# Attention bursts between expert matmuls: the two halves of each burst exchanged

### What is the reference?

```python
# attention: batch 4, 8 heads, 768 tokens, head size 48
for t in range(S):
    kt, vt, rt = (k[:, :, t], v[:, :, t], r[:, :, t])
    cur = np.einsum('bhd,bhe->bhde', u[None] * kt, vt)
    y[:, :, t] = np.einsum('bhd,bhde->bhe', rt, state + cur)
    state = w[None, :, :, None] * state + np.einsum('bhd,bhe->bhde', kt, vt)
# x: 3072 tokens x 384
h = (x @ w1) * (x @ w2) @ w3          # w1, w2: 384x1024, w3: 1024x1024
x = h @ w_out                         # 1024x384
h = x @ w_in                          # 384x2048
out = (h * np.cos(h)) @ w_out2        # 2048x384
```

### What does the change do?

In a burst the matmuls of r with the state and the k-v sums come first, and masked scores times v and the scores second. The accumulation flags follow (`apply` opens the bank, `inside` closes it). The waits for scaled k, scaled r and masked scores move to the middle. The semaphore that told of scores and sums is split in two, and VectorE adds the second state before it masks the scores.

```diff
         def scale_k_dims(n):
             dve.wait_ge(s_krT[n % 2], 16 * (n // 2 + 1))
             if n >= 2:
-                dve.wait_ge(s_x[0], n - 1)
-                dve.wait_ge(s_x[1], n - 1)
+                dve.wait_ge(s_sc[0], n - 1)
+                dve.wait_ge(s_sc[1], n - 1)
...
             new_state(n, 0)
             if (n + 1) % CH:
                 decay_second(n)
+            if n + 1 < NCH:
+                dve.wait_ge(s_x[1], n + 1)
+                new_state(n, 1)
             dve.wait_ge(s_halves, 4)
             dve.wait_ge(*diagonal_done(n))
-            dve.wait_ge(s_x[1], n + 1)
+            dve.wait_ge(s_sc[0], n + 1)
+            dve.wait_ge(s_sc[1], n + 1)
             mask_scores(n)
-            if n + 1 < NCH:
-                new_state(n, 1)
...
             def inside(sub, h):
                 return mm(outputs(sub, h), v_raw[half[sub], n % 3, h, :], scores[half[sub], n % 2, h, :],
-                          start=h == 0, stop=False, skip_group_check=True)
+                          start=False, stop=True, skip_group_check=True)
 
             def apply(sub, h):
                 return mm(outputs(sub, h), state[half[sub], n % 2, h, :], rT_sc[half[sub], n % 2, h, :],
-                          start=False, stop=True, skip_group_check=True)
+                          start=h == 0, stop=False, skip_group_check=True)
 
             if sums:
-                pe.wait_ge(s_kTs, m + 1)
-                pe.wait_ge(s_rTs, m + 1)
                 pe.wait_ge(s_ksc, m + 1)
                 pe.wait_ge(s_v[m % 3], 16 * (m // 3 + 1))
-                pe.wait_ge(s_A, m)
                 pe.wait_ge(s_S1, m)
                 pe.wait_ge(s_S0, m + 1)
             if outs:
-                pe.wait_ge(s_A, n + 1)
                 pe.wait_ge(s_S1, n + 1)
                 pe.wait_ge(s_S0, n + 1)
                 if n >= 1:
...
             for h in range(H):
                 for sub in range(2):
                     if outs:
-                        inside(sub, h)
-                    if sums:
-                        score(1 - sub, h)
-            for h in range(H):
-                for sub in range(2):
-                    if outs:
-                        ins = apply(sub, h)
-                        if h == H - 1:
-                            ins.then_inc(s_y, 1)
+                        apply(sub, h)
                     if sums:
                         ins = sum_kv(1 - sub, h)
                         if h == H - 1:
                             ins.then_inc(s_x[1 - sub], 1)
+            if sums:
+                pe.wait_ge(s_kTs, m + 1)
+                pe.wait_ge(s_rTs, m + 1)
+                pe.wait_ge(s_A, m)
+            if outs:
+                pe.wait_ge(s_A, n + 1)
+            for h in range(H):
+                for sub in range(2):
+                    if outs:
+                        ins = inside(sub, h)
+                        if h == H - 1:
+                            ins.then_inc(s_y, 1)
+                    if sums:
+                        ins = score(1 - sub, h)
+                        if h == H - 1:
+                            ins.then_inc(s_sc[1 - sub], 1)
```

More of the change, by code:

```diff
@@ L246, in build @@
     s_diag0, s_diag = sem("early_diagonal_set"), sem("diagonal_set")
-    s_x = [sem(f"scores_and_sums_done{i}") for i in range(2)]
+    s_x = [sem(f"sums_done{i}") for i in range(2)]
+    s_sc = [sem(f"scores_done{i}") for i in range(2)]
     s_y = sem("y_done")
@@ L941, in first_scores @@
             dve.wait_ge(*diagonal_done(0))
+            dve.wait_ge(s_sc[0], 1)
+            dve.wait_ge(s_sc[1], 1)
             mask_scores(0)
@@ L1184, in first_burst @@
                 for sub in range(2):
-                    mm(p_s[half[sub], h * SUB:(h + 1) * SUB], kT_sc[half[sub], 0, h, :], rT_sc[half[sub], 0, h, :],
-                       start=True, stop=True, skip_group_check=True)
+                    ins = mm(p_s[half[sub], h * SUB:(h + 1) * SUB], kT_sc[half[sub], 0, h, :], rT_sc[half[sub], 0, h, :],
+                             start=True, stop=True, skip_group_check=True)
+                    if h == H - 1:
+                        ins.then_inc(s_sc[sub], 1)
                     ins = mm(p_kv[dims[1 - sub], h * D:(h + 1) * D], k_sc[half[sub], 0, h, :], v_raw[half[sub], 0, h, :],
```

### What does the profiler show before the change?

One profiled execution on the slowest core, in us unless ns is written; L12 is line 12 of the kernel. 1 busy time (PEld: TensorE's weight loads), 2 busy tenths in 40 slices (PEclk: granted clock), 3 DMA queues, 4 the chain that ended last, 5 costly groups with the idle time before them and its releaser, 6 DMA issues.

```text
span 788.8 us, 15799 instructions
## 1 busy us (share of the span) xinstructions
PE 782.2 (99%) x6500; PEld 673.7 (85%) x6500; DVE 431.4 (55%) x640; ACT 376.9 (48%) x647; POOL 349.3 (44%) x278
## 2 busy tenths in 40 slices
PE   9999999999999999999999999999999999999998
PEld 6899999888998889998888888888888888888886
DVE  7997755543645433123388555546554554654553
ACT  4534222222222222223377667656665765665664
POOL 2647766555656553212134434334333442433432
PEclk9999999999999999999999999999999999999999
DMA  8765344342434321202121010000001001001001
GB/s 336 267 228 168 113 146 154 89 145 78 131 113 144 89 89 29 74 8 73 61 80 41 1 41 0 1 23 18 1 1 40 1 1 40 1 1 40 1 1 40
DMA packets 47594, 57.32 MB, mean 73 GB/s; under 512 B 21793, under 2 KB 34210, under 8 KB 47522
## 3 DMA queue, kind: packets, MB, share of 16 engines
q1 hardware_dynamic: 34898, 45.83, 18.0%
q10 hardware_dynamic: 12624, 10.49, 4.3%
HBM read 46.86 MB, written 9.44 MB: 71 GB/s over the span
## 4 chain that ended last, share of the span: by engine, by line
PE 92%; DMA 3%; DVE 2%; issue 1%; POOL 1%; SPq 0%; ACT 0%; ACTq 0%; DVEq 0%; POOLq 0%
PE p_h L1173 25%; PE p_acc L1173 13%; PE p_a L1173 12%; PE p_b L1173 12%; PE p_out L1395 8%; PE p_out L1391 8%; PE p_out L1392 8%; PE p_y L1213 2%; PE p_s L1197 2%; PE p_y L1209 2%; DMA w_raw<-in_moe_w3t 1%; DMA kr_raw<-in_kr_tokens 1%; PE p_kv L1201 1%; DMA stage_a<-in_moe_w_out 1%; DVE kT_sc L885 0%
## 5 line engine op out<-in xcount | busy, mean ns | idle before, releaser
L630 POOL TENSOR_TENSOR g_l<-g,g_h 128x512 fp32r<-128x512 f32 x96 | 149.9, 1562 | 241.5 <-ACT g_h L820 241.5
L494 POOL TENSOR_TENSOR g_l<-g,g_h 128x384 fp32r<-128x384 f32 (+1 forms) x56 | 70.4, 1257 | 132.5 <-ACT g_h L667 132.5
L1122 DVE TENSOR_TENSOR g<-angle,p_h 128x512 f32<-128x512 f32 x96 | 65.9, 686 | 109.2 <-ACT angle L829 109.2
L1391 PE MATMUL p_out<-g_h,wq_l 128*128 128x512 f32 x288 | 112.0, 389 | 0.0
L1392 PE MATMUL p_out<-g_h,wq_h 128*128 128x512 f32 x288 | 112.0, 389 | 0.0
L1173 PE MATMUL p_h<-y_h,wi_l 128*128 128x512 f32 x288 | 112.0, 389 | 0.0
L1173 PE MATMUL p_h<-y_l,wi_h 128*128 128x512 f32 x288 | 112.0, 389 | 0.0
L1173 PE MATMUL p_h<-y_h,wi_h 128*128 128x512 f32 x288 | 112.0, 389 | 0.0
L971 DVE TENSOR_TENSOR g<-g,p_b 128x384 f32<-128x384 f32 (+1 forms) x56 | 34.2, 610 | 113.3 <-PE p_b L1173 111.8
L820 ACT CAST g_h<-g 128x512 fp32r<-128x512 f32 x96 | 59.7, 622 | 67.4 <-PE p_out L1395 42.2
L662 ACT COPY g<-p_a 128x384 f32<-128x384 f32 (+1 forms) x56 | 29.5, 527 | 118.1 <-PE p_a L1173 114.7
(11 more groups left out here) (118 smaller groups left out, 1639.2 us busy)
## 6 DMA issues: line engine op xcount, KB each, us to landing
krT_raw<-in_kr_dims SPq DMA_DIRECT2D x24, 512.0 KB, 4.3
kr_raw<-in_kr_tokens SPq DMA_DIRECT2D x24, 384.0 KB, 4.9
v_raw<-in_v_tokens SPq DMA_DIRECT2D x24, 192.0 KB, 5.0
x_raw<-y_transposed SPq DMA_DIRECT2D x24, 192.0 KB, 2.5
out<-out_sb SPq DMA_DIRECT2D x17, 256.0 KB, 2.0
stage_b<-in_moe_w_in SPq DMA_DIRECT2D x8, 384.0 KB, 3.1
stage_b<-in_moe_w_out SPq DMA_DIRECT2D x8, 384.0 KB, 3.0
y_transposed<-yT ACTq DMA_DIRECT2D x24, 96.0 KB, 2.6
```

Of the source, the lines that this page charges most:

```text
L494: nc.gpsimd.tensor_tensor(g1_l[:, n % 2, cols], g1[:, n % 2, cols], g1_h[:, n % 2, cols].bitcast(F32), ALU.subtract).then_inc(s_gl, 1)
L630: nc.gpsimd.tensor_tensor(g2_l[:, par, :], g2[:, par, :], g2_h[:, par, :].bitcast(F32), ALU.subtract).then_inc(s_g2l, 1)
L1122: nc.vector.tensor_tensor(g2[:, n % 2, :], angle[:, n % 2, :], p_h[n % 4][:, :], ALU.mult).then_inc(s_g2, 1)
L1391: mm(bank[t][:, :], wq_l[:, f, cols], g2_h[:, f % 2, :], start=f == 0, stop=False)
```

### How long did it take before?

| | us |
|---|---|
| median of 3 | 789.66 (789.54 to 790.84) |
| profiled execution | 790.34 |
| its span | 788.8 |
| TensorE busy | 782.2 (99%) |
| VectorE busy | 431.4 (55%) |
| ScalarE busy | 376.9 (48%) |
| GpSimd busy | 349.3 (44%) |
| granted TensorE clock | 1.0 of full speed |

### What was predicted before the run?

The prediction took TensorE to bound the kernel, busy 782.2 of 788.8 us. It summed 789.7 - 1.2 (waits for scaled r) + about 0.5 (waits in the middle) = 789.0 us, range 787.8 to 791.2.

### What happened to the run time?

New time over old: 1.0018, so close to no change.

| | before | after |
|---|---|---|
| median of 14 runs each, us | 789.60 (788.86 to 790.84) | 790.84 (790.14 to 791.89) |
| profiled execution / its span, us | 790.34 / 788.8 | 791.89 / 790.4 |
| TensorE busy, us | 782.2 | 784.3 |

The ratio after to before is 1.0018, with a 95% interval of 1.0011 to 1.0025: the kernel became slower by 0.9 to 2.0 us. The direction was not the forecast one (789.0 us, a little faster); the time lies inside the range given.

A forecast was written before the change was run, and what follows sets the result against it.

The forecast's parts named there:

- TensorE sets the end, and its matmuls stay the same: Whole kernel: TensorE is busy 782.2 of 788.8 us; the exchange keeps all matmuls, shapes and pairings, so only waits can move.
- The waits cost nothing at the head: Head of a burst: waits there cost nothing that shows; the weight load idles 0.25 us with more or fewer waits.
- The early waits for scaled r go, 1.2 us: Before a burst's first matmul: TensorE's three waits for the next chunk's scaled r, 1.2 us in all, are no longer needed.
- Four waits in the middle cost 0 to 0.05 us a burst, about 0.5 us in all: Middle of each of 23 bursts: four satisfied waits may show among 15 ns matmul records, up to 1.1 us in all.
- The strongest way to the other side: Middle of bursts: each wait stalls issue some 40 ns, 3.7 us in 23 bursts, less 1.2 won, giving 792.2 us.

### Why was the prediction wrong?

The main cause of the loss is the second wait instruction in the middle of each burst.
| wait instructions in the middle of a burst | order | burst, us | kernel, us | ratio to before (95%) |
|---|---|---|---|---|
| none (before) | old | 2.196 | 789.60 | 1 |
| none | new | 2.196 | 789.16 | 0.9993 (0.9984 to 1.0002) |
| one | new | 2.196 | 788.88 | 0.9990 (0.9981 to 0.9999) |
| two (the change) | new | 2.279 | 790.84 | 1.0018 (1.0011 to 1.0025) |
| two | old | 2.242 | 790.29 | 1.0007 (0.9999 to 1.0016) |
| three | new | 2.385 | 793.73 | 1.0060 (1.0043 to 1.0077) |

The kernel times come from three comparisons, in which the kernel before took 789.3 to 789.6 us; the ratios are each within one.

Point by point, what the prediction said and what the runs showed:

- TensorE sets the end, and its matmuls stay the same. Right. It is busy 99% of the span in both profiles, with 6,500 records each. With all waits ahead of the burst, the new order takes 2.196 us a burst, exactly as the old one.
- The waits cost nothing at the head. Right: with all waits moved back there the loss was gone, and the gap from the last big matmul to the first one of a burst is 0.27 us with five wait instructions at the head (before) as with three (after).
- The early waits for scaled r go, 1.2 us. Right in kind: none is left in the profiles with that wait in the middle. Its size was that of one execution. Three other kernels that keep this wait at the head showed 0.8, 0.5 and 0.2 us of it in one profile each, so 1.2 us is the upper end of four. By the start stamps, all gaps ahead of the 23 bursts together shrank by 1.6 us between the two profiles, with these 1.2 us in them. The kernel with one wait instruction, which keeps this gain and pays nothing in the bursts, is 0.5 us faster than the kernel before by the medians (788.88 against 789.40 us, ratio 0.9990, 0.9981 to 0.9999).
- Four waits in the middle cost 0 to 0.05 us a burst, about 0.5 us in all. This is the step that failed, and it turned the sign. It measured 0.083 us a burst and 1.9 us in all. The four waits were counted as four small prices that the stream of 15 ns matmuls would mostly cover. What counts is how many wait instructions they become, each 0.105 to 0.111 us of the sequencer, against the lead it has there. The step could be read before the change: in the raw records of the kernel before, two wait instructions start 0.105 to 0.111 us apart 81 times. What that trace did not hold is two of them close together where the lead is short.
- The strongest way to the other side: each wait in the middle stalls the issue by about 40 ns, 0.16 us a burst, 792.2 us. The right kind of loss at twice its size: four waits held the sequencer for 0.22 us, and 0.14 us of it were hidden. It was given too little weight beside the 1.2 us of gain, which was the surer-looking number because the profile printed it.

The sum with the measured terms: 789.6 + 1.9 in the bursts - 0.2 to 1.2 at their heads gives 790.3 to 791.3 us; measured 790.8.

That the time still lies inside the range given, 787.8 to 791.2 us, is owed to the width of the range and not to the mechanism.

One thing stays open in part: two wait instructions cost 0.046 us in the old order and 0.083 us in the new. In the old order the second half is due later (0.931 against 0.838 us), so they are hidden but for 0.008 us at the switch; how this grows to 0.046 us by the end was not isolated. In the new order the scores, the slowest matmuls, lose the 0.09 us of start that they had over the outputs. That is read from the start stamps; no run isolates it.

### What carries over to other kernels?

Before moving waits, count the wait instructions and not the lines: here three, four and six waits in the middle became one, two and three wait instructions and one wait on a weight load, and each wait instruction stops the sequencer for about 0.11 us even when it is long satisfied. Behind matmuls of 0.17 us, with a lead of 3.2 us, five were free; between matmuls of 15 ns, with a lead of 0.14 us, only one was. So keep waits ahead of a burst of small matmuls, split them off only where what they wait for is really late, and never ask twice for the same value there.

### What did the runs show of the hardware?

Wait instructions of TensorE's sequencer that are already satisfied follow each other at 0.105 to 0.111 us, though each is recorded with 0.051 us only.

In a burst of small matmuls the sequencer's lead over the array is short: about 0.14 us, in which 12 matmul records and 10 weight loads have still to start. Behind 128x384 matmuls it was 3.2 us, with 17 matmuls and 16 weight loads. The Trainium skill, page "Advanced Engine Details and Errata", section "Engine Queue Depths", gives TensorE a queue of 64 and adds that tiling complicates it. The runs here show a lead of 22 instructions at the middle of the burst and 33 at its head; whether the queue is shorter here or only not full was not tried.
